# Attention with a window of 128: the two triangles of a block's scores folded into one square

**Profiler page.** How to read it: one execution, slowest core, us unless ns; L and a number is a source line. 1 busy time by engine, 2 the same in 40 slices (tenths; PEclk the granted TensorE clock), 3 DMA queues, 4 the chain that set the end, 5 groups by cost and what they waited for, 6 DMA issues and landing times.

```text
span 1030.0 us, 24041 instructions
## 1 busy us (share of the span) xinstructions
PE 975.0 (95%) x5907; PEld 778.3 (76%) x5911; DVE 486.3 (47%) x1714; ACT 483.3 (47%) x1164; POOL 227.6 (22%) x355
## 2 busy tenths in 40 slices
PE   5999999997899999999999999789999999999995
PEld 3777777774688888888888888558888888888884
DVE  4788787778456234562546622745111151111141
ACT  5878888783346334363535533425222252222251
POOL 2233334432012111111212111211111121212211
PEclk7999999999999999999999999899999999999999
DMA  5233333353663211542335410067111151111110
GB/s 179 78 118 124 124 104 114 124 179 125 228 213 131 102 42 48 179 158 80 102 139 197 170 60 32 14 210 284 49 43 41 41 181 63 41 41 41 41 43 1
DMA packets 45124, 110.36 MB, mean 107 GB/s; under 512 B 5932, under 2 KB 6812, under 8 KB 45088
## 3 DMA queue, kind: packets, MB, share of 16 engines
q1 hardware_dynamic: 36064, 86.91, 25.0%
q0 software_dynamic: 8880, 22.43, 6.1%
q10 hardware_dynamic: 144, 0.60, 0.2%
HBM read 86.32 MB, written 25.46 MB: 109 GB/s over the span
## 4 chain that ended last, share of the span: by engine, by line
PE 75%; DVE 8%; issue 6%; ACT 6%; DMA 1%; DVEq 1%; SPq 1%; ACTq 0%; POOL 0%; POOLq 0%
PE y_ps L1008 10%; PE y_ps L1010 9%; PE y_ps L1009 9%; PE h_ps L1008 9%; PE h_ps L1009 9%; PE h_ps L1010 9%; PE hT_ps L1075 4%; PE scores L317 2%; ACT probs L465 2%; PE x_ps L993 2%; PE attn_out L368 2%; PE attn_misc L395 2%; DVE scores L575 2%; PE turned L344 2%; PE g_ps L1055 2%
## 5 line engine op out<-in xcount | busy, mean ns | idle before, releaser
L1008 PE MATMUL h_ps<-slots,xhi 128*128 (+1 forms) x440 | 180.9, 411 | 5.4 <-DVE xlo L1160 5.0
L1008 PE MATMUL y_ps<-slots,hThi 128*128 x440 | 181.7, 413 | 3.9 <-DVE hTlo L1215 3.9
L1010 PE MATMUL y_ps<-slots,hTlo 128*128 x440 | 174.7, 397 | 0.0
L1009 PE MATMUL y_ps<-slots,hThi 128*128 x440 | 174.5, 397 | 0.0
L1009 PE MATMUL h_ps<-slots,xhi 128*128 (+1 forms) x440 | 173.8, 395 | 0.0
L1010 PE MATMUL h_ps<-slots,xlo 128*128 (+1 forms) x440 | 173.5, 394 | 0.0
L1215 DVE TENSOR_TENSOR hTlo<-hT_ps,hThi 128x512 fp32r<-128x512 f32 x110 | 70.9, 686 | 181.5 <-ACT hThi L1139 181.4
L1108 ACT ACTIVATE hid<-h_ps 128x512 f32<-128x512 f32 x110 | 65.9, 599 | 192.0 <-PE h_ps L1010 192.0
L1160 DVE TENSOR_TENSOR xlo<-x_ps,xhi 128x512 fp32r<-128x512 f32 x57 | 39.4, 691 | 238.7 <-ACT xhi L1114 235.1
L1134 ACT ACTIVATE yrow<-y_ps,paybuf 128x512 f32<-128x512 f32 x55 | 37.8, 687 | 218.2 <-PE y_ps L1010 218.2
L859 DVE TENSOR_TENSOR slots<-staging,slots 128x1024 f32 (+1 forms) x96 | 114.6, 1251 | 6.3 <-ACT slots L853 3.8
(11 more groups left out here) (188 smaller groups left out, 1448.6 us busy)
## 6 DMA issues: line engine op xcount, KB each, us to landing
staging<-in_w SPq DMA_DIRECT2D x48, 1024.0 KB, 6.1
xin<-bucket SPq DMA_DIRECT2D x57, 256.0 KB, 2.7
raw<-in_qk SPq DMA_DIRECT2D x24, 520.0 KB, 3.5
values<-in_v SPq DMA_DIRECT2D x24, 256.0 KB, 3.6
bucket<-zeros POOLq DMA_DIRECT2D x10, 264.0 KB, 3.1
bucket<-zeros SPq DMA_DIRECT2D x6, 264.0 KB, 2.8
paybuf<-bucket POOLq DMA_DIRECT2D x55, 8.0 KB, 2.1
consts<-in_consts ACTq DMA_DIRECT2D x1, 584.0 KB, 5.7
```

The costliest lines, as they stand in the source:

```text
L1008: pe.matmul(out, lhs_hi[:, c, :], hi, start=(start and k == 0), stop=False, skip_group_check=True)
L1009: pe.matmul(out, lhs_hi[:, c, :], lo, start=False, stop=False, skip_group_check=True)
L1010: mm = pe.matmul(out, lhs_lo[:, c, :], hi, start=False, stop=(stop and k == len(chunks) - 1), skip_group_check=True)
```

**Starting point.**

| what | value |
| --- | --- |
| measured time, median of 3 | 1034.35 us (1032.49 to 1036.17) |
| the profiled execution's own time | 1031.53 us |
| span of the profile | 1030.0 us |
| granted clock of TensorE, mean | 0.985 |
| PE, DVE, ACT, POOL busy over the span | 95%, 47%, 47%, 22% |
| exponentials (ACT, 260 columns and 132 columns) | 192 operations |
| transposes of probabilities (PE) | 352 operations |

**Computes.**

```python
# B, H, S, D = 4, 8, 768, 64; n_sink 4, window 128
scores = scale * np.matmul(q, k.transpose(0, 1, 3, 2))
rel = pos[:, None] - pos[None, :]
keep = (pos[None, :] < n_sink) | ((rel >= 0) & (rel < window))
scores = np.where(keep, scores, -1000000000.0)
a = np.exp(scores - np.max(scores, axis=-1, keepdims=True))
a = a / (np.sum(a, axis=-1, keepdims=True) + 1e-09)
x = np.matmul(a, v)                  # then rows of 512 = 8 heads of 64
x = moe(x); out = moe2(x)            # 3072 rows, 8 experts each, top 1
```

**Modification.** For every block but the first, a row of queries sees the keys of its own block up to the diagonal and those of the block before it beyond the diagonal, so the two triangles fill one square. VectorE copies one triangle over the other in PSUM under a bit mask (`copy_predicated`), then takes one minimum of the two heads over the square and the sinks. Exponentials, transposes and the copy out of PSUM have the square alone. ScalarE now copies all four pairs, into `folded`, and VectorE parts them again into two triangles with a product with a 0/1 mask, 512 columns in one operation (`split_own`), as the product with the values wants both blocks of keys. The scale and its sign move into the rounding of the queries. In the second block of a batch VectorE first overwrites the four sink keys of the preceding block, which are the sinks themselves.

```diff
-    masks = cst("masks").rearrange("p (a n) -> p a n", a=4)
+    folded = sb("folded", [P, PAIRS, 2, P], F32)
...
             for hh in range(2):
-                for c in range(1 if i == 0 else 0, 2):
-                    at = (2 * hh + c) * P
-                    mm = pe.transpose(bank[:, at:at + P], probs[:, g % 2, 2 * k + hh, c * SIDE:c * SIDE + P], ident)
+                mm = pe.transpose(bank[:, hh * P:(hh + 1) * P], probs[:, g % 2, 2 * k + hh, SIDE:KEYS], ident)
...
         def weigh(j, b):
             i, k0, g = of(j)
-            pair_out(j, b)
-            pair_out(j + 1, b)
+            if i == 0:
+                pair_out(j + 1, b)
+            else:
+                pe.wait_ge(own_split, pairs_split(j + 1, b))
...
-            nc.scalar.copy(q_hi[:, g % 2, :, :], raw_q(g)).then_inc(q_rounded, 1)
+            nc.scalar.activation(q_hi[:, g % 2, :, :], raw_q(g), ACT.Copy, scale=-SCALE).then_inc(q_rounded, 1)
...
-                h, lo = 2 * k + hh, P if i == 0 else 0
-                e = nc.scalar.activation(probs[:, g % 2, h, lo:], s_ps[s % 2][:, hh, lo:KEYS], ACT.Exp,
+                h = 2 * k + hh
+                e = nc.scalar.activation(probs[:, g % 2, h, P:], s_ps[s % 2][:, hh, P:KEYS], ACT.Exp,
...
         def out_T(j, b):
             i, k, g = of(j)
-            if k < PAIRS - 1:
-                act.wait_ge(turned, b * STEPS + (j + 1))
-                if has(b, j - 4):
-                    act.wait_ge(pv_done, b * QSTEPS + (j // 2 - 1))
-                pair_copy(nc.scalar.copy, j).then_inc(pT_act, 1)
+            act.wait_ge(turned, b * STEPS + (j + 1))
+            if has(b, j - 4):
+                act.wait_ge(pv_done, b * QSTEPS + (j // 2 - 1))
+            nc.scalar.copy(probsT[:, k, :, 1, :] if i == 0 else folded[:, k, :, :],
+                           bank_of(j)[:, 0:2 * P].rearrange("p (h n) -> p h n", h=2)).then_inc(pT_act, 1)
...
         def highest(s, b):
...
-            for hh in range(2):
-                scored = s_ps[s % 2][:, hh, lo:KEYS]
-                last = nc.vector.tensor_tensor_reduce(scored, scored, masks[:, i if i < 2 else 2 + i % 2, lo:], -SCALE,
-                                                      LARGE, ALU.add, ALU.min, nmax[:, s % 2, hh:hh + 1])
-            last.then_inc(max_ready, 1)
-
-        def out_T(j, b):
-            if j % 4 == PAIRS - 1:
-                dve.wait_ge(turned, b * STEPS + (j + 1))
-                if has(b, j - 4):
-                    dve.wait_ge(pv_done, b * QSTEPS + (j // 2 - 1))
-                pair_copy(nc.vector.tensor_copy, j).then_inc(pT_dve, 1)
+            scored = s_ps[s % 2]
+            if i == 1:
+                nc.vector.memset(scored[:, :, 0:NSINK], -NEG).then_inc(folded_own, 1)
+                dve.wait_ge(folded_own, folds(s, b) - 1)
+                dve.sem_inc(dve_steps, 1)
+            if i == 0:
+                fold = nc.vector.copy_predicated(scored[:, :, SIDE:KEYS], bits_for_pair("unseen"),
+                                                 cst("big")[:, 0:1].unsqueeze(2).broadcast_to([P, 2, P]))
+            else:
+                fold = nc.vector.copy_predicated(scored[:, :, SIDE:KEYS],
+                                                 bits_for_pair("upper" if own_side(i) == 1 else "lower"),
+                                                 scored[:, :, 0:P])
+            fold.then_inc(folded_own, 1)
+            dve.wait_ge(folded_own, folds(s, b))
+            nc.vector.tensor_reduce(nmax[:, s % 2, :], scored[:, :, P:KEYS], AX.X, ALU.min).then_inc(max_ready, 1)
+
+        def split_own(j, b):
+            i, k, g = of(j)
+            if i > 0:
+                dve.wait_ge(pT_act, b * STEPS + (j + 1))
+                sides = cst("own_before")[:, own_side(i) * P:(own_side(i) + 2) * P]
+                nc.vector.tensor_tensor(probsT[:, k, :, :, :],
+                                        folded[:, k, :, :].unsqueeze(2).broadcast_to([P, 2, 2, P]),
+                                        sides.rearrange("p (c n) -> p c n", c=2).unsqueeze(1)
+                                        .broadcast_to([P, 2, 2, P]), ALU.mult).then_inc(own_split, 1)
+
+        def sinks_out(j, b):
...
             if has(b, s):
                 highest(s, b)
+            if has(b, s - 3):
+                split_own(s - 3, b)
             if has(b, s - 2):
-                out_T(s - 2, b)
+                sinks_out(s - 2, b)
```

More of the change, by code:

```diff
@@ L55 @@
 NW1 = 4
-_widths = [("ident", P), ("masks", 4 * KEYS), ("before", P), ("descend", E), ("bucket0", 2 * E),
+_widths = [("ident", P), ("upper", P), ("lower", P), ("unseen", P), ("own_before", 3 * P), ("big", 2), ("before", P), ("descend", E), ("bucket0", 2 * E),
            ("pay", TILES * PAY), ("k128", E * TILES), ("upto", E * E), ("tgrid", TMAX * E), ("tline", TMAX),
@@ L96, in constants @@
     put("before", r < j)
[L100 to L106, removed]
+    put("upper", j > r)
+    put("lower", j <= r)
+    put("unseen", (j > r) | (j < NSINK))
+    put("own_before", np.concatenate([r <= j, r > j, r <= j], 1))
+    put("big", np.full((P, 2), -NEG))
     put("descend", E - np.arange(E)[None])
@@ L141, in attention, with bits_for_pair @@
     oT = sb("oT", [P, PAIRS, P], F32)
-    masks = cst("masks").rearrange("p (a n) -> p a n", a=4)
+    folded = sb("folded", [P, PAIRS, 2, P], F32)
+    def bits_for_pair(name):
+        return cst(name).bitcast(I32).unsqueeze(1).broadcast_to([P, 2, P])
     gate_wide = sb("gate_wide", [P, PAIRS, GATE_COLS], F32)
@@ L183, in attention @@
     turned = sem("turned")
-    pT_dve = sem("pT_dve")
     pT_act = sem("pT_act")
+    own_split = sem("own_split")
+    folded_own = sem("folded_own")
     pv_done = sem("pv_done")
@@ L247, in keys_of, with bank_of, pairs_split, folds @@
                 k_hi[:, pairs, g % 2, :], k_lo[:, pairs, g % 2, :])
-    def pair_copy(copy, j):
+    def bank_of(j):
         i, k, g = of(j)
-        bank = t_ps[(5 * g + [0, 1, 2, 4][k]) % 2][:, :].rearrange("p (h c n) -> p h c n", h=2, c=2)
-        lo = 1 if i == 0 else 0
-        return copy(probsT[:, k, :, lo:, :], bank[:, :, lo:, :])
+        return t_ps[(5 * g + [0, 1, 2, 4][k]) % 2]
+    def pairs_split(j, b):
+        return b * (STEPS - PAIRS) + (j // STEPS) * (STEPS - PAIRS) + j % STEPS - PAIRS + 1
+    def folds(j, b):
+        return b * (STEPS + PAIRS) + (j // STEPS) * (STEPS + PAIRS) + j % STEPS + 1 + min(max(j % STEPS - 3, 0), PAIRS)
+    def own_side(i):
+        return 1 if i == 0 or i % 2 == 1 else 0
     def first_piece(s, b):
@@ L322, in pair_out @@
         def pair_out(j, b):
[L324 to L328, removed]
+            pe.wait_ge(pT_act, b * STEPS + (j + 1))
         def turn(j, b):
@@ L332, in turn @@
             pe.wait_ge(probs_ready, b * STEPS + (j + 1))
-            bank = t_ps[(5 * g + [0, 1, 2, 4][k]) % 2]
+            bank = bank_of(j)
             if k == 0:
@@ L564, in split_q @@
             dve.wait_ge(q_rounded, b * NBLK + (g + 1))
-            nc.vector.tensor_tensor(q_lo[:, g % 2, :, :], raw_q(g), q_hi[:, g % 2, :, :].bitcast(F32), ALU.subtract)\
+            nc.vector.scalar_tensor_tensor(out=q_lo[:, g % 2, :, :], in0=raw_q(g), scalar=-SCALE,
+                                           in1=q_hi[:, g % 2, :, :].bitcast(F32), op0=ALU.mult, op1=ALU.subtract)\
               .then_inc(q_split, 2)
@@ L569, in highest @@
             i, k, g = of(s)
-            lo = P if i == 0 else 0
             dve.wait_ge(scores_ready, b * STEPS + (s + 1))
             dve.sem_inc(dve_steps, 1)
-            for hh in range(2):
-                scored = s_ps[s % 2][:, hh, lo:KEYS]
-                last = nc.vector.tensor_tensor_reduce(scored, scored, masks[:, i if i < 2 else 2 + i % 2, lo:], -SCALE,
-                                                      LARGE, ALU.add, ALU.min, nmax[:, s % 2, hh:hh + 1])
-            last.then_inc(max_ready, 1)
```

**Effect.** The kernel now needs 3.4% more time.

The change makes the kernel slower: 1068.53 us (1067.51 to 1071.5) against 1035.26 us for the kernel before on the same chip, a ratio of 1.0337 (1.0318 to 1.0355). The prediction of 1049 us had the direction and under half of the size; the time lies above its range of 1034 to 1064 us.

What follows compares the result with a forecast made beforehand. The prediction took VectorE to become the attention's limit, its block rising from 7.38 to 9.85 us busy and taking about 10.1 us against 9.29; 0.8 us times 20 blocks adds 16 us, giving 1049 us, range 1034 to 1064 us.

Steps and rivals of the forecast that it cites:

- VectorE becomes the limit and the other engines' savings turn into waiting: Attention blocks: VectorE's 9.85 us exceeds the old period of 9.29, so what TensorE and ScalarE save becomes waiting.
- The folding costs up to 0.15 us more a pair than the two masked minima: VectorE, per pair: predicated copy of 256 columns, a wait and a reduction of 264 cost 0 to 0.15 us more.
- VectorE is busy 9.85 us of a block and, with 3% of idle, the block takes 10.1 us: VectorE's attention block: 7.38 - 0.69 + 2.86 + about 0.3 = 9.85 us; some 3% of idle gives about 10.1 us.
- the 3%: Attention block: the idle share forecast to remain once VectorE is the limit, taking 9.85 us to about 10.1 us.
- Only 20 of the 24 blocks are touched, 0.8 us each, 16 us in all: Attention: each batch's first block, lacking a preceding window, is untouched; the other 20 lose 0.8 us each, 16 us.
- the forecast's 0.8: Attention: the forecast rise per touched block, from 9.29 to about 10.1 us, 0.8 us.
- the term for VectorE's work: Attention: VectorE's longer block, 0.8 us times 20 blocks, forecast to add 16 us.
- The sum has no other term: Whole kernel: the forecast adds only the attention's 16 us, all on the path, since experts start when attention ends.
- "only" 79% busy: VectorE in the attention before the change: it fills 79% of the time, 7.38 us of each 9.29 us block.

**Why the time rose by over twice what was predicted.**

The main cause is VectorE's occupancy by the parting: 80 products of 512 columns at 0.69 us each, 55.6 us of new work on an engine that then set the pace. In the kernel before, 80 products of the same width (0.75 us each), put in at the same place with nothing waiting for them, raised the time from 1033.9 to 1056.1 us, 22.2 us more, against the 33.3 us that the change lost. With the parting at half its width, 256 columns, the changed kernel took 1056.5 us instead of 1068.5. With the parting left out of it, in one run, the attention ended 38 us earlier, 0.9 us before its end in the unchanged kernel; a part of these 38 us belongs to gaps at the jumps of VectorE's loop and to half clock on TensorE (both below), of which that run has none and less.

The steps of the prediction, one by one:

- *VectorE becomes the limit and the other engines' savings turn into waiting.* Right. TensorE's busy time fell by 7.3 us and ScalarE's by 8.9 us in a stretch of 35 us, and the exponentials waited 98.5 us for VectorE's minimum.
- *The folding costs up to 0.15 us more a pair than the two masked minima.* Right: the predicated copy and the reduction take 0.81 us from start to start; the two minima took 0.74 us (120.95 to 121.69 us in the trace before).
- *VectorE is busy 9.85 us of a block and, with 3% of idle, the block takes 10.1 us.* The 10.1 was luck, for two errors nearly cancelled. The durations were summed, but operations of VectorE in a row overlap by about 0.08 us: the parting holds the engine 0.60 us, not 0.71, and the busy time of a block is 9.2 us. The idle time left is 1.1 us and not 0.3, of it 0.70 us for a round trip through ScalarE (minimum, exponentials, copy of the sinks) that VectorE waits out in its own order; the same wait, 0.69 us a block, stood in the trace before and was left out of the 3%. Together 10.3 us in the kernel as changed, and 10.04 us with VectorE's loop written out.
- *Only 20 of the 24 blocks are touched, 0.8 us each, 16 us in all.* The count was wrong. In the first block of a batch VectorE also folds, with 256 and 264 columns for a pair in 0.81 us where two minima of 132 columns took 0.47, and partings of the block before run into it. With the loop written out and TensorE's clock held at 2.4 GHz, the two intervals in which this block is walked took 10.12 and 9.83 us, where they had taken 8.81 and 8.88, and a steady block (one with none of these around it) 10.13 us against 9.29, which is the forecast's 0.8. So the term for VectorE's work was mis-sized: 16 us were forecast, and 20.7 us remain when the other two terms are taken out. In that trace 18 blocks in a row, three of them first blocks, took 16.8 us more than before (69.18 to 250.49 us, before 63.78 to 228.25), where 15 blocks at 0.8 us make 12.
- *The sum has no other term.* This is the step that failed most, for two terms, 14 us together, were not in it:
  - The loop on VectorE, in which it walks the batches: with it written out, the changed kernel took 1059.7 us instead of 1068.5, 8.8 us less. In the profile VectorE stood still for 2.95 us at each of the loop's two jumps back, 5.9 us together. One packet of the instruction queue that the profile's page names q14 (31 packets, 0.25 MB) arrives in each gap; they are two of ten on that queue between 105 and 240 us, and in the kernel before none comes on it in this stretch. With 30 instructions put ahead of the loop the gaps were gone, and two packets came; that kernel took 1066.4 us, not clearly less than 1068.5, so what the gaps cost by themselves is not shown. The Trainium skill, page "Runtime: NRT & Kernel Launch", section "Instruction fetch mechanics", says that a taken branch to code outside the two pages of instructions held has to fetch it first; the gaps and the packets agree. That the place of the loop against those pages is the reason fits that rule of the Trainium skill and the run with the 30 instructions, but where the pages begin was not seen.
  - TensorE's clock: with half of its transposes gone, TensorE waited more for VectorE (28.3 us in all for the subtraction of the sinks, against 7.5 us before), and where a batch begins it dropped to 1.2 GHz for about 10 us (a mean of 0.61 over 13 us around a batch's first block); scores came late enough for VectorE to wait 2.3 us. With VectorE's loop written out and zero products added to keep TensorE busy, the clock stood at 2.4 GHz and the time fell from 1059.7 to 1054.5 us, 5.2 us.

The three terms are 20.7, 8.8 and 5.2 us. The loop and the clock were taken away one behind the other, so each is the size that it has once those before it are gone. The 20.7 us are what was then left above the kernel before; that the three add up to the whole loss, 34.7 us in these runs, is so by construction and proves nothing. The zero products have a small price of their own in them: a steady block took 10.13 us with them and 10.04 us without.

What the change was to save was small even without the parting: in the one run without it the steady block went from 9.29 to 8.83 us.

What stays open: the part of the 8.8 us beyond the gaps, about 3 us, is ascribed to waits on register values only by argument; and whether another engine could part the triangles at less cost was not tried.

**What to carry to other kernels.**

Before work is moved to an engine that is "only" 79% busy, add up its block in the new order with start-to-start times, over every block that it walks, and look for the waits that it opens itself; here such a wait, 0.70 us a block before and after, stayed, so that the spare share was not all free time. A cheap test for such a move is to add the work alone, into a spare tile, to the old kernel: here that showed 22 of the 33 us in one experiment. When VectorE became the limit here, the jumps of its loop and the clock of TensorE, which now idled, came onto the path as well: look for a gap released by nothing at the loop's end, and at the granted clock's row.

**What the runs showed of the hardware that was not expected.**

- At a jump back in VectorE's loop the engine stood still for 2.95 us or for 0.46 us, by where the loop lay in the instruction stream: 30 instructions ahead of it decided (2.95 us without, 0.46 us with them). One packet of the instruction queue came in the gap:

```profile
q14 instruction: 1, 0.01, 0.9%
```

  This row is from the view of the DMA queues after the change, 126.1 to 129.3 us: packets, MB, share of 16 engines.
- Added matmuls on zeros made a kernel faster (1059.7 to 1054.5 us): the granted clock over 35 us of the attention went from 0.90 to 1.00.
- The same VectorE operation took longer where one of GpSimd ran beside it: with 256 columns, three of the four partings of a block lasted 0.41 to 0.45 us and the third, beside GpSimd's subtraction for the keys, 0.59 us; of the four products added to the kernel before, three lasted 0.69 to 0.75 us and the one beside that subtraction 0.99 us. That GpSimd is the reason was not tried by itself.
- VectorE's predicated copy of 256 columns and reduction of 264 columns in PSUM took 0.43 us each, about as long as the fused masked minimum of 260 columns (0.45 us), which does both a sum and a minimum; column for column, one fused operation did the work of two plain ones here.
